# Both attention steps of the first tile side by side ahead of the layers, and the first tile in one full-width pass

**Trace summary.** How to read it: one execution, slowest core, us unless ns; L and a number is a source line. 1 busy time by engine, 2 the same in 40 slices (tenths; PEclk the granted TensorE clock), 3 DMA queues, 4 the chain that set the end, 5 groups by cost and what they waited for, 6 DMA issues and landing times.

```text
span 1016.9 us, 25016 instructions
## 1 busy us (share of the span) xinstructions
PE 953.7 (94%) x10584; PEld 786.7 (77%) x10584; DVE 630.1 (62%) x823; ACT 322.1 (32%) x564; POOL 273.6 (27%) x261
## 2 busy tenths in 40 slices
PE   3668888999899989999999999999999999999998
PEld 2667777777677767778777888888888888888887
DVE  8585876867487757767774445555555555555554
ACT  2425244342424433343425444122121121211211
POOL 6577445343244414342442344000000000000000
PEclk6799999999999999999999999999999999999999
DMA  8250220202031102203002131000000000000000
GB/s 256 65 146 21 80 59 24 80 2 80 3 80 41 41 3 79 79 2 79 2 3 64 62 94 32 1 0 31 0 31 0 0 31 0 31 0 0 32 1 32
DMA packets 26671, 42.34 MB, mean 42 GB/s; under 512 B 2256, under 2 KB 19664, under 8 KB 26576
## 3 DMA queue, kind: packets, MB, share of 16 engines
q1 hardware_dynamic: 26576, 40.91, 13.4%
HBM read 36.18 MB, written 4.72 MB: 40 GB/s over the span
## 4 chain that ended last, share of the span: by engine, by line
PE 86%; DVE 7%; issue 4%; POOL 2%; ACT 1%; DMA 0%; DVEq 0%; SPq 0%; POOLq 0%; ACTq 0%
PE ph L460 37%; PE acc L469 13%; PE acc L471 12%; PE acc L470 12%; PE ps L365 4%; DVE q_w L651 3%; PE py L407 1%; PE ps L407 1%; PE py L403 1%; DVE q_w L610 1%; POOL k_t L831 1%; PE ps L353 1%; PE py L433 1%; PE ps L403 1%; PE ps L360 1%
## 5 line engine op out<-in xcount | busy, mean ns | idle before, releaser
L579 ACT ACTIVATE g_hi<-g 128x512 fp32r<-128x512 f32 (+1 forms) x208 | 124.5, 599 | 470.4 <-PE acc L471 405.5
L730 DVE TENSOR_TENSOR g_lo<-g,g_hi 128x512 fp32r<-128x512 f32 (+1 forms) x208 | 151.6, 729 | 156.9 <-ACT g_hi L579 154.3
L469 PE MATMUL acc<-g_lo,w_hi 128*128 128x512 f32 (+1 forms) x624 | 242.5, 389 | 2.9 <-DVE g_lo L730 2.8
L471 PE MATMUL acc<-g_hi,w_hi 128*128 128x512 f32 (+1 forms) x624 | 233.5, 374 | 0.0
L470 PE MATMUL acc<-g_hi,w_lo 128*128 128x512 f32 (+1 forms) x624 | 233.2, 374 | 0.0
L460 PE MATMUL ph<-x_hi,w_lo 128*128 128x512 f32 (+1 forms) x624 | 168.9, 379 | 5.5 <-issue 3.9
L460 PE MATMUL ph<-x_lo,w_hi 128*128 128x512 f32 (+1 forms) x624 | 166.0, 375 | 0.0
L460 PE MATMUL ph<-x_hi,w_hi 128*128 128x512 f32 (+1 forms) x624 | 165.6, 374 | 0.0
L716 DVE TENSOR_TENSOR g<-ph,g 128x512 f32<-128x512 f32 (+1 forms) x112 | 68.7, 613 | 129.9 <-ACT g L561 129.5
L469 PEld LDWEIGHTS acc<-g_lo,w_hi 128*128 128x128 f32 x624 | 117.6, 188 | 28.0 <-DVE g_lo L730 4.1
L471 PEld LDWEIGHTS acc<-g_hi,w_hi 128*128 128x128 f32 x624 | 117.7, 189 | 21.6
(11 more groups left out here) (71 smaller groups left out, 709.2 us busy)
## 6 DMA issues: line engine op xcount, KB each, us to landing
a_t<-alpha SPq DMA_DIRECT2D x12, 512.0 KB, 3.8
k_t<-k SPq DMA_DIRECT2D x12, 512.0 KB, 5.3
v_t<-v SPq DMA_DIRECT2D x12, 512.0 KB, 5.9
q_raw<-q SPq DMA_DIRECT2D x24, 192.0 KB, 4.7
out<-prob SPq DMA_DIRECT2D x5, 768.0 KB, 3.5
x_all<-w_in SPq DMA_DIRECT2D x16, 192.0 KB, 3.8
x_all<-w_out SPq DMA_DIRECT2D x16, 192.0 KB, 4.2
q_raw<-w_in SPq DMA_DIRECT2D x8, 192.0 KB, 2.4
```

Source lines behind the costliest of these rows:

```text
L469: pe.matmul(acc[:, m, cols], w_hi[:, f, part], g_lo[:, f % 2, cols], start=(f == 0), stop=False)
L471: mm = pe.matmul(acc[:, m, cols], w_hi[:, f, part], g_hi[:, f % 2, cols], start=False, stop=(f == NF - 1))
L579: act.activation(g_hi[:, f % 2, cols], g[:, f % 2, cols], ACT.Copy).then_inc(g_hi_made, 1)
L730: dve.tensor_tensor(g_lo[:, f % 2, cols], g[:, f % 2, cols], g_hi[:, f % 2, cols].bitcast(F32), ALU.subtract).then_inc(g_lo_made, 1)
```

**Starting point.**

| what | before |
|---|---|
| time, median of 3 runs (lowest to highest) | 1020.03 us (1018.5 to 1020.66) |
| the profiled execution's own time | 1018.69 us |
| its span | 1016.9 us |
| TensorE matmul busy | 953.7 us (94%) |
| DVE busy | 630.1 us (62%) |
| ScalarE busy | 322.1 us (32%) |
| GpSimd busy | 273.6 us (27%) |
| mean granted TensorE clock | 0.976 of full speed |

**Task.**

```python
for t in range(S):
    state = alpha[:, :, t, :, None] * state + np.einsum('bhd,bhe->bhde', k[:, :, t], v[:, :, t])
    y[:, :, t] = np.einsum('bhd,bhde->bhe', q[:, :, t], state)
...
h = x @ w_in
g = h - np.tanh(h)
return (g @ w_out).astype(np.float32)
...
h = x @ w_in
g = np.maximum(h, 0.0) + alpha * np.minimum(h, 0.0)
return (g @ w_out).astype(np.float32)
```

**Change tried.** Both steps of tile 0 go through the seven levels before the layers, each in a lane of its own: lane 1 has its own alpha, q, `tree`, `near` and `prob` buffers (in memory that is free at that time) and its own PSUM banks (those of `acc` and `ph`). In the order of each engine, a level of step 0 is followed by the same level of step 1. Both outputs follow. The first tile then takes one full-width pass; the `KT` and `ST` work of both its steps stands in the first four slots, and tile 1's attention in slots 2 and on. For tile 0, ScalarE copies the left totals of the tree into PSUM, from which DVE reads them, and places `near` in `prob` for step 0, DVE for step 1 (GpSimd did it). In every tile the first two multiplications of q (by alpha over all elements, then over half of them) become four over interleaved halves, the second half by the pair products of the tree. The `w_lo` of the twelve later weight blocks is made by DVE in the full-width pass (it was GpSimd), and the zeros in `q_w` are written by ScalarE. The loads of alpha, k and q of both steps come first, then weight block 0, v of both steps, and the other blocks. The core of the diff:

```diff
-BEFORE = [[("level", 0, level)] for level in range(1, LEVELS + 1)] + [[("Y", 0, 0)]]
+
+BEFORE = [[("level", j, level) for j in range(STEPS_A_TILE)] for level in range(1, LEVELS + 1)]
+BEFORE += [[("Y", j, 0)] for j in range(STEPS_A_TILE)]
+BEFORE[1].append(("clear", 0, 0))
+BEFORE[2].append(("clear", 1, 0))
-BESIDE_HALF = beside({1: 3}, 3)
-for _h, _w in enumerate([("KT", 0, 0), ("KT", 0, 1), ("ST", 0, 0)]):
-    BESIDE_HALF[_h].insert(0, _w)
+BESIDE_FIRST = beside({0: 2, 1: 16}, 2)
+
+LEFT_OVER = [[("KT", 0, 0), ("KT", 0, 1)], [("ST", 0, 0), ("KT", 1, 0)], [("KT", 1, 1)], [("ST", 1, 0)]]
+LEFT_OVER += [[] for _ in range(HALF_SLOTS - len(LEFT_OVER))]
...
 W_FIRST = 4
-W_BEFORE = {j + 2: [j] for j in range(W_FIRST)}
-W_HALF = {2 * j + 1: [W_FIRST + j] for j in range(NF - W_FIRST)}
+W_BEFORE = {2: [0], 3: [1], 4: [2], 6: [3]}
+W_LO_BEFORE = {6: [0, 1], 7: [2, 3]}
+W_BESIDE = {2 * j + 1: [W_FIRST + j] for j in range(NF - W_FIRST)}
...
+def lane_of(a, j):
+
+    return (j, 0) if first(a) else (0, STEPS_A_TILE * a + j - 1)
...
+        with ExitStack() as before_passes:
+            def early(name, shape):
+                return before_passes.enter_context(nc.sbuf_tensor(name, shape, F32))
+
+            second_q_raw = early("second_q_raw", [128, X, 2, C])
+            second_prob = early("second_prob", [128, DUO * H, C])
...
+        a_t = [sb("a_t", [128, X * C])[:, :], second_a_t[:, :]]
+        q_raw = [sb("q_raw", [128, X, 2, C]), second_q_raw]
+        q_w = [sb("q_w", [128, X, 2, C]), q_end[:, :].rearrange("p (x s t) -> p x s t", x=X, s=2)]
+        prob = [sb("prob", [128, DUO * H, C]), second_prob]
+        near = [sb("near", [128, DUO * H, NEAR]), x_all[:, 2, TT:2 * TT].rearrange("p (h t) -> p h t", h=DUO * H)]
+        tree = [[None] + [sb(f"tree{j}", [128, X * C >> j])[:, :] for j in range(1, LEVELS)], [None]]
+        tree[1].append(x_all[:, 0, TT:TT + X * C // 2])
+        at = TT
+        for j in range(2, LEVELS):
+            tree[1].append(x_all[:, 1, at:at + (X * C >> j)])
+            at += X * C >> j
...
+        score_banks = [[ps[:, 0, :], ps[:, 1, :]], [acc[:, 0, :], acc[:, 1, :]]]
+        y_banks = [[py[:, :], ps[:, 0, :]], [ph[:, 0, :], acc[:, 0, :]]]
+        left_banks = [[py[:, :], acc[:, 2, :]], [ph[:, 0, :], ph[:, 1, :]]]
+
+        def scores_of(lane, e):
+            return score_banks[lane][(e - 1) % 2][:, 0:512 if e == 8 else 256]
+
+        def left_totals(lane, l):
+            return left_banks[lane][l % 2][:, 0:X * C >> l]
...
+        def left_for_q(lane, l, rows, of_copy):
+
+            half, nb = scale_left_right(l)
+            if of_copy:
+                t4 = left_totals(lane, l)[rows].rearrange("p (x n) -> p x n", x=X).unsqueeze(3)
+            else:
+                t4 = tree[lane][l - 1][rows, :].rearrange("p (x n two) -> p x n two", x=X, two=2)[:, :, :, 0:1]
+            return t4.to_broadcast([64, X, nb, half])
+
...
             for h, work in enumerate(BEFORE):
                 attention(work, 0)
                 weights(0, W_BEFORE.get(h, []))
-            split(0, 0, 0, HALVES[0])
+            split(0, 0, 0)
             for h in range(HALF_SLOTS):
-                layer(h, 0, 0, 0, HALVES[0])
-                attention(BESIDE_HALF[h], 0)
-                weights(0, W_HALF.get(h, []))
-                if h == HALF_SLOTS - 3:
-                    split(0, 1, 0, HALVES[1])
-            for h in range(HALF_SLOTS):
-                layer(h, 0, 1, 0, HALVES[1])
-                attention(BESIDE[h], 1)
+                layer(h, 0, 0, 0)
+                attention(LEFT_OVER[h], 0)
+                attention(BESIDE_FIRST[h], 1)
+                weights(0, W_BESIDE.get(h, []))
                 if h == LAST_IN + 1:
-                    split(0, 2, 1, ALL)
+                    split(0, 1, 1)
             def tile_before_last(i, beside):
                 for h in range(HALF_SLOTS):
-                    layer(h, 0, i + 1, i, ALL)
+                    layer(h, 0, i, i)
                     attention(beside[h], i + 1)
...
-            load_step(0, 0)
+            load_alpha_k_q(0, 0)
+            load_alpha_k_q(0, 1)
             for f in range(NF):
-                if f == W_FIRST:
-                    load_step(0, 1)
-                if f == NF - 2:
+                if f == 1:
+                    load_v(0, 0)
+                    load_v(0, 1)
+                if f == RAW[0]:
                     load_step(1, 0)
                 load_weights(0, f)
...
+            def clear_pads(lane):
+
+                for hh in range(2):
+                    rows = slice(64 * hh, 64 * hh + 64)
+                    act.activation(q_w[lane][rows, :, 1 - hh, :], zeros_over([X, C], rows),
+                                   ACT.Copy).then_inc(pads_cleared[lane], 1)
+
...
+            def copy_left_totals(lane, l):
+
+                act.wait_ge(tree_made[lane], l - 1)
+                if l > 3:
+                    act.wait_ge(q_grown[lane], 2 * (l - 1))
+                act.activation(left_totals(lane, l), tree[lane][l - 1].rearrange("p (n two) -> p n two", two=2)[:, :, 0],
+                               ACT.Copy).then_inc(left_copied[lane], 1)
+
+            def place_near_first(lane):
+
+                act.wait_ge(masked[lane], MASKED)
+                for i in range(NB):
+                    t = slice(NEAR * i, NEAR * i + NEAR)
+                    act.activation(prob[lane][t, :, t], near[lane][t, :, :], ACT.Copy).then_inc(placed[lane], 1)
...
+                    if what == "clear":
+                        clear_prob(j)
+                    if what == "level" and first(a) and l < LEVELS - 1:
+                        copy_left_totals(j, l + 1)
+                    if what == "level" and first(a) and l == LEVELS - 1 and j == 0:
+                        place_near_first(j)
...
+                for side in range(2):
+                    if side == 1:
+                        dve.wait_ge(tree_made[lane], TREE * n + 1)
+                    for hh in range(2):
+                        rows = slice(64 * hh, 64 * hh + 64)
+
+                        def of_side(ap):
+                            return ap.rearrange("p x (n two) -> p x n two", two=2)[:, :, :, side]
+
+                        by = (of_side(a_t[lane][rows, :].rearrange("p (x t) -> p x t", x=X)) if side == 0
+                              else tree[lane][1][rows, :].rearrange("p (x n) -> p x n", x=X))
+                        dve.tensor_tensor(of_side(q_w[lane][rows, :, hh, :]), of_side(q_raw[lane][rows, :, hh, :]), by,
+                                          ALU.mult).then_inc(q_grown[lane], 1)
...
+                if l == LEVELS - 1 and first(a) and j > 0:
+                    place_near_first(lane)
...
             for h, work in enumerate(BEFORE):
-                before(work, 0)
-                attention(work, 0)
-                weights(W_BEFORE.get(h, []))
-            split(0, 0, 0, HALVES[0])
+                for step in work:
+                    before([step], 0)
+                    attention([step], 0)
+                weights(W_LO_BEFORE.get(h, []))
+            split(0, 0, 0)
...
+                slot(h, 0, 0, BESIDE_FIRST[h], 1, LEFT_OVER[h])
+                weights(W_BESIDE.get(h, []))
...
-                attention(BESIDE_HALF[h], 0)
-                w_low(0, W_HALF.get(h, []))
-            for h in range(HALF_SLOTS):
-                attention(BESIDE[h], 1)
+                attention(BESIDE_FIRST[h], 1)
```

More of the change, by code:

```diff
@@ L170, in attention_mlp, with lanes @@
         raw2 = [t[:, :, :, :].rearrange("p x s t -> p (x s t)")[:, 2 * DM * i:2 * DM * i + 2 * DM]
-                for t in (q_raw, q_w) for i in range(2)]
+                for t in (q_raw[0], q_w[0]) for i in range(2)]
         def raw(which, f):
             return (raw1, raw2)[which][f % RAW[which]]
-        def scores_of(e):
-            return ps[:, (e - 1) % 2, 0:512 if e == 8 else 256]
+        score_banks = [[ps[:, 0, :], ps[:, 1, :]], [acc[:, 0, :], acc[:, 1, :]]]
[5 more added lines that the diff above has]
+            return left_banks[lane][l % 2][:, 0:X * C >> l]
+        def lanes(name):
+            return [sem(f"{name}{lane}") for lane in range(2)]
         zeroed = sem("zeroed")
         const = sem("const")
-        ld_s, ld_a, ld_q = sem("ld_s"), sem("ld_a"), sem("ld_q")
+        ld_s, ld_a, ld_q = sem("ld_s"), lanes("ld_a"), lanes("ld_q")
         ld_k = [sem("ld_k0"), sem("ld_k1")]
@@ L217, in halves, with totals @@
             return ap.rearrange("p (n two h) -> p n two h", two=2, h=half)
-        def totals(l, rows, side, pairs=False):
+        def totals(lane, l, side):
             half, nb = scale_left_right(l)
[L222 to L226, removed]
-            return t3.to_broadcast([128, X * nb, half])
+            t = a_t[lane] if l == 1 else tree[lane][l - 1]
+            t3 = t[:, :].rearrange("p (n two) -> p n two", two=2)[:, :, side:side + 1]
+            return t3.to_broadcast([128, X * nb, half])
```

(95 more changed lines are left out.)

280 lines of the change are left out of this document (144 added, 136 removed).

**Outcome.** Run time went down by 3.0%.

The changed kernel takes 989.23 us, the median of 4 runs (987.1 to 994.65); the kernel before, run beside it, takes 1020.35 us (1018.5 to 1023.76). The ratio is 0.9699 with a 95% interval of 0.9651 to 0.9748. The profiled execution of after has a span of 985.4 us, against 1016.9 us before: 31.5 us less.

A forecast was written before the change was run, and what follows sets the result against it. The half passes were taken to be held by attention's serial levels and weights, everything after by TensorE. Removing them (-140), one full-width pass (+104) and a longer stage ahead (+11) gave -25 us: 994 us, range 983 to 1007.

The forecast's parts named there:

- What bounds the kernel there: First tile's two half-width passes: TensorE is not the limit; time is lost to attention's serial chain of levels and to weights.
- The new pass at 104 us: Tile 0's full-width pass: steady 92 us, plus about 4 us left-over KT and ST work, plus twelve w_lo; put at 104.
- the twelve `w_lo` on DVE: In the new full-width pass, DVE makes twelve w_lo of 1.05 us each, within 80 us of DVE work.
- The stage ahead 11 us longer: Before the layers: with the second step added, first layer matmul comes at 53 us, 11 later than before.
- A level of both lanes: Stage ahead of the layers: POOL needs some 4.3 us a level for two interleaved lanes, against 3.6 before.
- The two more output products: Stage ahead of the layers: the second Y, at half clock, adds 4 us.
- Everything after it unchanged: After the first tile's pass: TensorE bounds everything and that part is unchanged, so the -25 us is all on the path.
- The new multiplication of q: Steady passes: it takes DVE time off passes that TensorE bounds, so it gains nothing there.
- -140: Start of the layers: both half passes removed, about 140 us (182 less 41.7).
- The way to a slower kernel: Wide pass: late w_lo hold TensorE, pass 122 us, stage ahead ends at 64 us, kernel about 1024 us; slower 0.04.

**Why the prediction was right, and which of its terms were off.**

The main cause of the 31 us: the two half-width passes of the first tile took 138.1 us, of which TensorE was without work for 25.5, and the one full-width pass takes 97.7 us, with 5.8 without work. That is a fall of 40.4 us, for 9.1 us more ahead of the layers. About half of it, 19.7 us, is time that TensorE had spent without work; the other 20.7 us is busy time, in part only moved ahead (one step's matmuls) and in part saved, as two half-width groups of matmuls take longer than one of full width. A half-width slot is half as long, but the attention and the weight blocks that stand beside the pass are as much work as before for DVE and ScalarE, which take it in order between the layer's own steps. Experiments split the 40.4 us. With the first tile back in two half passes, and both attention steps still ahead, the kernel took 1008.5 us (989.2 after, 1020.2 before), and the tile 115.6 us: 17.9 us come from the full width, and 22.5 us from taking a step out of the half passes together with the rest of the change, which that kernel kept.

**What bounds the kernel there: right.** The prediction said that TensorE isn't the limit in the half passes, which lose time to the chain of levels and to the weights. A first test refined it. With one step beside each half pass instead of two beside the second, the tile took as long (116.2 us), which the chain of levels alone doesn't explain: the half pass with a step and no weights took 51.3 us, the one with a step and twelve weight blocks 64.9 us, and one with weights and no step 41.5 us. With the weights prepared ahead, 64.9 fell to 56.7 us, and TensorE's wait of 4.7 us for the step's last multiplication was gone. It is the two together, on DVE and ScalarE, that don't fit in half-width slots; this is shown for these 8.2 us. The packed second half pass, with two steps and no weights, took 74.1 us of which TensorE worked 63.1, so two steps alone don't fit either.

**The new pass at 104 us: too long.** Between the same marks as in the prediction (first layer matmul to that of the next pass, 51.4 to 152.3 us) it takes 100.9. The prediction took a steady pass of 92 us and 4 us of left-over work, which leaves about 8 us as the price of the twelve `w_lo` on DVE, and that price was wrong. They took more DVE time than forecast, 17.8 us (1.48 us each) and not 12.6 (1.05 each). With the first tile in half passes and GpSimd without work beside them, the same instruction took 0.96 us. But DVE had the room: its idle time before `g` fell from 21.4 us in a steady pass of before to 5.9 us here, and TensorE waited for DVE only 1.5 us in the pass. Work of an engine that isn't the bottleneck was priced as if it lay on the path. A second error went the other way: the steady pass that the 92 us were read from does take 92.1 us from mark to mark, but the two passes like it that follow took 96.0 and 96.7, and after the change the three took 94.7, 94.7 and 95.0.

```profile
L826 DVE TENSOR_TENSOR w_lo<-x_all,w_hi 128x768 fp32r<-128x768 f32 x12 | 17.8, 1484 | 6.8 <-ACT w_hi L687 6.8
...
L836 DVE TENSOR_TENSOR w_lo<-x_all,w_hi 128x768 fp32r<-128x768 f32 x14 | 13.4, 958 | 3.5 <-ACT w_hi L697 3.3
```

(The first line is of after, 51 to 154 us; the second of the kernel with two half passes, 49 to 91 us.)

**The stage ahead 11 us longer: right, 9.7 measured, by terms that were off.** A level of both lanes was priced at 4.3 us and takes 3.53. What made it shorter is the copy of the left totals to PSUM, which the prediction left out: with them read from SBUF a level of both lanes took 4.4 us and the layers began 4.4 us later. Against that, two pauses of TensorE (3.71 and 3.30 us) weren't foreseen. That the two steps run side by side is worth 10.2 us: with the steps one after the other the layers began at 61.6 us and the kernel took 1000.1 us. The two more output products came at the higher clock (granted 0.98 of full speed from 44 to 47 us; 1.11 to 1.13 us for 32 matmuls, against 1.94 and 1.97 at a granted 0.50 before), so they cost 1 us and not 4.

**Everything after it unchanged: right.** The four steady passes with attention take 374.1 us before and 374.0 after. The new multiplication of q saves DVE time in them (64.9 us before in a window of 92 us, 61.0 us after in one of 91) and moves nothing, as forecast.

**The sum.** -140 + 104 + 11 gave -25 and 994 us; measured were -31 and 989.2 us, within the range of 983 to 1007. Of the 6 us of difference the pass makes 3.1, the stage ahead 1.3, and the place of the mark 1.3, as the first matmul of tile 1's pass comes 3.5 us after the start of its `x_hi` copy before, and 4.8 us after it now. The way to a slower kernel, with late `w_lo` holding TensorE, did not come about.

What stays open: without weights beside them the two half passes still took 107.9 us together (56.7 and 51.2), 10.2 more than the full-width pass with its weights. So the weights account for 8.2 of the 18.5 us by which one step beside each half pass was slower than the full width (116.2 against 97.7), and half width costs something whatever stands beside it. Nine matmuls at half width take 1.08 us where those of full width take 2.04, which over 32 such groups is 3.8 us (32 x (2 x 1.08 - 2.04)). Another part is the low clock after the 14.6 us that TensorE waited before the first of these passes, which the full-width kernel doesn't have; the rest wasn't taken apart.

**What to carry to other kernels.**

When narrow passes are used to start early, count the side work per slot on each in-order engine: attention and weight preparation did not shrink with the width here, and two kinds of side work that fit alone need not fit together. Preparing one more chain ahead of the pass is cheap where it can run beside another that is bound by latency (here 3.5 us a level for two, 2.6 for one). Price work moved to another engine by that engine's idle time in the stage, not by its duration.

**What the runs showed of the hardware.**

**Instructions wait behind data, in part.** The two pauses of 3.71 and 3.30 us lie in the middle of groups of scores, 128 matmuls and as many weight loads apart, and no semaphore explains them. In the trace of after, the queues from 16 to 20 us (packets, MB, share of 16 engines) hold one instruction packet among a thousand of data:

```profile
q1 hardware_dynamic: 1066, 1.49, 104.2%
q8 instruction: 1, 0.02, 1.6%
```

In the trace of after an instruction packet landed 1.3 and 0.9 us after TensorE had stopped (17.35 and 22.65 us); with the loads of v and of the weights held back it landed 0.7 and 0.9 us before (16.2 and 19.7 us). In all four cases TensorE went on 2.4 to 2.6 us behind the packet. So data in the queues isn't the whole of it: with the queues empty the pauses were still 1.77 and 1.66 us. From one such restart to the next it took 3.5 to 3.9 us with the queues empty, and 5.2 to 5.8 us with data beside. Where nothing else held the scores, TensorE was through with 128 of them in 1.9 us (18.64 to 20.58 us) and stood for the rest; where it waited for GpSimd in between, the pause was only 0.28 us. The Trainium skill, in Runtime: NRT & Kernel Launch, section Instruction fetch mechanics, says that an engine's instructions are fetched by DMA in blocks of 256 and that the cost of crossing a block is mostly hidden. The distance of 256 agrees; "mostly hidden" agrees with the pauses of 0.28 to 0.46 us and not with those of 1.7 to 3.7, where scores of 32 columns came without a wait between them or data filled the DMA engines.

**DVE and GpSimd slow each other, and an operand in PSUM avoids it.** In the stage ahead of the layers the same multiplication on 64x512 elements took 0.68 us with one operand in PSUM and 0.92 to 1.01 us with both in SBUF, beside the same GpSimd work, which itself went from 1.13 to 1.46 us. Without GpSimd beside it the shape took 0.69 us with both in SBUF too (59.1 us, one step of tile 1 beside each half pass), so it isn't the operand in PSUM as such that is quicker. The `w_lo` above, with both inputs in SBUF, agrees: 0.96 us with GpSimd idle, 1.48 us with it at work. The Trainium skill, in SBUF — State Buffer, section Who interferes with whom, says that a DVE instruction with two inputs in SBUF contends with a GpSimd instruction that reads SBUF, and one with at most one such input does not; the runs agree in which is slowed.

**Idle time costs twice.** In the second half pass with both steps of tile 1 beside it TensorE waited 2.9 us for DVE before each output product (5.8 us in two waits); the second part of each product then ran at 420 ns a matmul where the first ran at 273. Around the first of the two the granted clock was 1.00 of full speed (the level of 2.4 GHz) from 120 to 122 us, while TensorE stood idle, and 0.50 (1.2 GHz) from 124 to 126 us. The mean of that half pass was 0.95. That is part of the 10.1 us of busy time by which two half passes exceed the full one.
